# Bank copies ahead of the fp16 halves, and the third and fourth weights prepared in other pairs

### Which function is being tuned?

```python
# attention: q, k, v (2, 8, 768, 64), decayed by lam per head, in blocks of 64
attn_out = _attn_ref(q, k, v, lam)
x = attn_out.transpose(0, 2, 1, 3).reshape(B, S, H * D)        # (2, 768, 512)
# first block
X = np.fft.fft(np.fft.fft(x, axis=1), axis=2)
u = x + np.real(X)
un = (u - mean(u)) / np.sqrt(var(u) + 1e-06)
u = u + np.maximum(un @ w_ch1, 0.0) @ w_ch2                    # 512 -> 2048 -> 512
# second block, with its own weights (the third and the fourth)
xn = (u - mean(u)) / np.sqrt(var(u) + 1e-06) * g_ln
out = u + np.maximum(xn @ w3, 0.0) @ w4                        # 512 -> 2048 -> 512
```

### What was edited?

In a pair from 24 on, TensorE's fourth round and VectorE's first sum wait for three copies instead of four, since ScalarE now copies `zz` out of the bank before the relu on `c2` (which waits for GpSimd's `middle_parts`), not after it. The high half of block 1 of a pair is made in the next pair. The fourth weight's largest magnitudes are taken in pairs 8 and 9, its scale in pair 10, its split in pairs 11 to 18. The third weight's magnitudes are all taken by VectorE, one in each of pairs 10 to 17 through a single buffer, its scale in pair 18, its split in pairs 20 to 27 with two chunks in pair 23 and none in 25. GpSimd does six of the third weight's eight `up_sums` before pair 24 (four before the change) and `scale_rows` after `fourth_sum`. Row statistics, square roots and normalisation stand in other pairs. The order of the SyncE queue follows. The counts of three semaphores that follow from the new order (`turns`, `scales`, `SCALE_ORDER`) are in parts of the diff left out here.

```diff
-TOPS = PAIR + 4
-LARGEST = {8: ((), (), (0,)), 9: ((2,), (4,), (6,)), 10: ((8,), (10,), (12,)), 11: ((14,), (), ())}
-LARGEST_ACT = {8: ((), (), (1,)), 9: ((), (3,), (5,)), 10: ((7,), (9,), (11,)), 11: ((13,), (15,), ())}
-W4_CHUNK = dict(zip(range(13, 21), range(SLOTS)))
-W3_CHUNK = dict(zip(range(22, 30), range(SLOTS)))
+TOPS4, TOPS3 = PAIR + 2, 2 * PAIR + 2
+LARGEST4 = {8: ((), (0,), (2,)), 9: ((), (4,), (6,))}
+LARGEST4_ACT = {8: ((), (1,), (3,)), 9: ((), (5,), (7,))}
+LARGEST3 = dict(zip(range(10, 18), range(SLOTS)))
+W4_CHUNK = dict(zip(range(11, 19), range(SLOTS)))
+W3_CHUNK = {20: (0,), 21: (1,), 22: (2,), 23: (3, 4), 24: (5,), 26: (6,), 27: (7,)}
+SCALE_ORDER = (0, 1, 4, 2, 3)
...
-        sum4, spread4 = [ring[1], ring[0]], part16(96 * KB, 2, 7, HT)
+        sum4, spread4 = ring[0], part16(96 * KB, 2, 7, HT)
         raw3, sum3 = [raw4[0], ring[1], raw4[1]], [ring[0], ring[2], ring[3]]
-        loose = part16(177 * KB, SLOT)
+        loose, raw_max = part16(177 * KB, SLOT), ring[1]
...
-            for j in range(2 * SLOTS):
-                m, c = divmod(j, SLOTS)
-                if j >= 4:
-                    sp.wait_ge((large_done, mag_done[2])[j % 2], (j - 4) // 2 + 1)
-                if m == 0:
-                    load_up(sp, 1, c, ring[j % 4], wmax_in[j % 4])
-                else:
-                    load_down(sp, 1, c, ring[j % 4], wmax_in[j % 4])
+            for c in range(SLOTS):
+                if c >= 4:
+                    sp.wait_ge((large_done, mag_done[2])[c % 2], (c - 4) // 2 + 1)
+                load_down(sp, 1, c, ring[c % 4], wmax_in[c % 4])
+
+            def load_w3_early(c):
+
+                if c > 0:
+                    sp.wait_ge(wred, 3 + c)
+                load_up(sp, 1, c, raw_max, w3max_in)
...
-            sp.wait_ge(mag_done[2], SLOTS)
+            sp.wait_ge(mag_done[2], SLOTS // 2)
+            load_w3_early(0)
             load_w4(0)
             load_w4(1)
-            for k in range(5):
-                flip(2, k)
+            load_w3_early(1)
+            load_w3_early(2)
             for c in range(SLOTS - 1):
+                for k in {0: (0,), 1: (1, 2), 2: (3, 4), 3: (5, 6)}.get(c, ()):
+                    flip(2, k)
                 send_w4(c)
                 if c + 2 < SLOTS:
                     load_w4(c + 2)
-                if c == 0:
-                    for k in (5, 6):
-                        flip(2, k)
+                if c + 3 < SLOTS:
+                    load_w3_early(c + 3)
+            load_w3(1)
             load_w3(0)
-            load_w3(1)
-            load_fold(0)
-            for k in range(3):
-                flip(GROUPS, k)
             send_w4(SLOTS - 1)
             load_w3(2)
+            load_fold(0)
+            for k in (0, 1, 2):
+                flip(GROUPS, k)
             load_fold(1)
-            for k in (3, 4, 5):
+            load_w3(3)
+            for k in (3, 4):
                 flip(GROUPS, k)
-            load_w3(3)
-            flip(GROUPS, 6)
+            load_w3(4)
+            for k in (5, 6):
+                flip(GROUPS, k)
             load_fold(2)
+            load_w3(5)
             load_fold(3)
-            load_w3(4)
-            load_w3(5)
             load_w3(6)
+            load_w3(7)
             load_fold(4)
-            load_w3(7)
...
-                pe.wait_ge(copy_out, 5 * m + 4)
+                pe.wait_ge(copy_out, 5 * m + 3)
                 product(n, a, S4, B22, True, round_done)
...
+                if n == TOPS4:
+                    spread_rows(3, 5)
+                if n == TOPS3:
+                    spread_rows(2, 3)
...
+                if n == TOPS4:
+                    spread_back(3, 5)
+                if n == TOPS3:
+                    spread_back(2, 3)
...
-                    if i == late + 2 and s > 0:
+                    if (s, i) in ((1, 2), (2, 1)):
                         deviation(prep)
...
                 if m > 0:
+                    block_hi(n - 1, 1)
                     block_hi(n - 1, 2)
                     block_hi(n - 1, 3)
-                if prep is not None and i == (0 if s == GROUPS else 2):
-                    deviation(prep)
                 act.wait_ge(round_done, 4 * m + 2)
                 if m == 0:
                     act.wait_ge(z22_out, SEVEN)
                     act.wait_ge(zq_done, 3 * m)
                     act.wait_ge(s_done, 4 * m)
                 nc.scalar.activation(c2, both[:], ACT.Copy, scale=H_SCALE2).then_inc(copy_out, 1)
-                if n in W3_CHUNK:
-                    up_hi(1, W3_CHUNK[n], (0,))
-                act.wait_ge(zq_done, 3 * m + 1)
-                nc.scalar.activation(c2[:, 0:HT], c2[:, 0:HT], ACT.Relu).then_inc(copy_out, 1)
+                for c in W3_CHUNK.get(n, ()):
+                    up_hi(1, c, (0,))
+                if prep is not None and i == 2:
+                    deviation(prep)
                 if prep is not None:
                     for k in X_HI[0].get(i, ()):
                         x_hi(prep, k)
                 if m > 0:
                     act.wait_ge(bl_done, 4 * m - 3)
                 nc.scalar.activation(zz, both[:], ACT.Copy, scale=H_SCALE2).then_inc(copy_out, 1)
-                if n in W3_CHUNK:
-                    up_hi(1, W3_CHUNK[n], (1,))
+                act.wait_ge(zq_done, 3 * m + 1)
+                nc.scalar.activation(c2[:, 0:HT], c2[:, 0:HT], ACT.Relu).then_inc(copy_out, 1)
+                for c in W3_CHUNK.get(n, ()):
+                    up_hi(1, c, (1,))
                 if i == 0 and s > GROUPS:
                     first_sum(s - 1)
                 if prep is not None:
                     act.wait_ge(bl_done, 4 * m)
                 nc.scalar.activation(zs4[:, 0:HT], both[:, 0:HT], ACT.Relu, scale=H_SCALE2).then_inc(copy_out, 1)
                 block_hi(n, 0)
+
+            def last_rows(n):
+
                 block_hi(n, 1)
-
...
-                if n == TOPS:
-                    tops(2, 5)
-                if n == TOPS + 1:
-                    power_of_two(3)
+                if n == TOPS4 + 1:
                     power_of_two(4)
                     dve.wait_ge(grow_in, 16)
                     nc.vector.tensor_scalar(grow, grow, wscale[:, 4:5], None, ALU.mult).then_inc(gs_done, 1)
+                if n == TOPS3 + 1:
                     out_scale(1)
+                if n in LARGEST3:
+                    largest(2, LARGEST3[n])
                 if prep is not None:
                     for k in X_FIRST[late].get(i, ()):
                         x_lo(prep, k)
                 dve.wait_ge(u2_out, n + 1)
                 nc.vector.scalar_tensor_tensor(z[n % 2][:, 1, 0:HT], seventh[:, 0:HT], H_SCALE, u2, ALU.mult,
                                                ALU.add).then_inc(z21_out, 1)
-                for j in LARGEST.get(n, ((),) * 3)[0]:
-                    largest(2 + j // SLOTS, j % SLOTS)
+                if n == TOPS4:
+                    tops(3, 5)
+                if n == TOPS3:
+                    tops(2, 3)
+                for c in LARGEST4.get(n, ((),) * 3)[0]:
+                    largest(3, c)
...
-                    if i == 2 * late:
+                    if i == 2 * late and s < 2:
                         statistics(prep, (0, 1))
-                    if i == 1 and s > 0:
+                    if i == 1 and s == 1:
                         statistics(prep, (2, 3))
-                    if i == late + 2:
+                    if s == 1 and i > 5:
+                        statistics(prep + 1, ((0, 1), (2, 3))[i - 6])
+                    if (s, i) in ((0, 3), (1, 2), (2, 1)):
                         row_scale(prep)
                         if s > 0:
                             normalise(prep, (0, 1))
+                    if (s, i) == (2, 2):
+                        normalise(prep, (2, 3))
...
-                if n == SEVEN - 1:
+                for c in LARGEST4.get(n, ((),) * 3)[2]:
+                    largest(3, c)
+                if n == SEVEN - 3:
                     statistics(GROUPS + 1, (0, 1))
+                if n == SEVEN - 2:
                     statistics(GROUPS + 1, (2, 3))
-                if n == TOPS - 1:
+                if n == TOPS3 - 1:
                     largest_of_all(2)
+                if n == TOPS4 - 1:
                     largest_of_all(3)
                     dve.wait_ge(gT_in, 16)
                     nc.vector.tensor_reduce(wmax[:, 4:5], gT, AX.X, ALU.max,
                                             apply_absolute_value=True).then_inc(wmax_done, 1)
-                if n == TOPS:
+                if n == TOPS4:
+                    walls(3, 5)
+                    power_of_two(3)
+                if n == TOPS3:
+                    walls(2, 3)
                     power_of_two(2)
...
-                dve.wait_ge(copy_out, 5 * m + 4)
+                dve.wait_ge(copy_out, 5 * m + 3)
                 dve.wait_ge(zq_done, 3 * m + 2)
```

(105 more changed lines are left out.)

64 lines of the change are left out of this document (30 added, 34 removed).

### Where does the old version spend its time?

One profiled execution on the slowest core, in us unless ns is written; L12 is line 12 of the kernel. 1 busy time (PEld: TensorE's weight loads), 2 busy tenths in 40 slices (PEclk: granted clock), 3 DMA queues, 4 the chain that ended last, 5 costly groups with the idle time before them and its releaser, 6 DMA issues. The chain is left out here.

```text
span 587.1 us, 11982 instructions
## 1 busy us (share of the span) xinstructions
PE 556.1 (95%) x4474; PEld 432.3 (74%) x4474; DVE 431.3 (73%) x690; ACT 305.9 (52%) x580; POOL 276.2 (47%) x264
## 2 busy tenths in 40 slices
PE   9999999999999999999989997979899999999994
PEld 5999887666666566666556666858788888888884
DVE  3556899798858666677884798877979688684547
ACT  1346576556844545453455456637544456444542
POOL 2669972476300042253765246883344645362123
PEclk9999999999999999999999999979999999999998
DMA  7999890000447874635369633314831636536101
GB/s 261 391 383 375 277 298 4 2 19 2 71 99 204 261 172 98 188 102 171 124 185 268 161 106 100 109 54 133 174 135 63 199 89 184 120 113 196 66 2 73
DMA packets 83563, 88.53 MB, mean 151 GB/s; under 512 B 39978, under 2 KB 65714, under 8 KB 82868
## 3 DMA queue, kind: packets, MB, share of 16 engines
q1 hardware_dynamic: 81156, 83.00, 48.2%
q10 hardware_dynamic: 1872, 3.21, 1.5%
q0 software_dynamic: 480, 1.57, 0.9%
HBM read 64.96 MB, written 13.64 MB: 134 GB/s over the span
## 5 line engine op out<-in xcount | busy, mean ns | idle before, releaser
L791 PE MATMUL bank<-arena 128*128 128x256 f16 x2016 | 258.1, 274 | 19.6 <-ACT arena L1276 8.3
L791 PEld LDWEIGHTS bank<-arena 128*128 128x128 f16 x2016 | 196.0, 98 | 75.5 <-ACT arena L1276 9.8
L812 PE MATMUL bank<-arena 128*128 128x512 f16 x576 | 144.1, 379 | 0.7 <-DVE arena L1675 0.4
L890 PE MATMUL bank<-arena 128*128 128x256 f16 x1008 | 126.0, 274 | 0.0
L890 PEld LDWEIGHTS bank<-arena 128*128 128x128 f16 x1008 | 99.1, 98 | 12.2 <-issue 0.3
L812 PEld LDWEIGHTS bank<-arena 128*128 128x128 f16 x576 | 56.0, 98 | 44.1 <-issue 0.8
L1787 DVE TENSOR_TENSOR arena<-arena 128x512 f16<-128x512 f32 (+1 forms) x72 | 65.2, 932 | 8.0 <-ACT arena L1233 8.0
L1233 ACT ACTIVATE arena<-arena 128x512 f16<-128x512 f32 (+1 forms) x96 | 53.4, 572 | 20.2 <-PE bank L890 9.3
L2153 POOL TENSOR_TENSOR arena<-arena 128x256 f32<-128x256 f32 x24 | 23.9, 998 | 72.3 <-ACT arena L1289 33.4
L1156 ACT ACTIVATE arena<-arena 128x512 f16<-128x512 f32 x48 | 30.2, 629 | 45.8 <-DVE arena L1717 43.1
L1667 DVE SCALAR_TENSOR_TENSOR arena<-arena 128x512 f16<-128x512 f32 x48 | 39.4, 821 | 18.6 <-ACT arena L1156 18.6
(11 more groups left out here) (145 smaller groups left out, 830.1 us busy)
## 6 DMA issues: line engine op xcount, KB each, us to landing
arena<-fold_dram SPq DMA_DIRECT2D x24, 896.0 KB, 5.1
arena<-w SPq DMA_DIRECT2D x48, 256.0 KB, 5.6
arena<-w SPq DMA_DIRECT2D x24, 512.0 KB, 6.3
arena<-attn SPq DMA_DIRECT2D x15, 512.0 KB, 6.9
fold_dram<-arena SPq DMA_DIRECT2D x8, 896.0 KB, 4.6
arena<-attn SPq DMA_DIRECT2D x4, 1024.0 KB, 10.5
out<-arena SPq DMA_DIRECT2D x12, 256.0 KB, 6.0
x_near<-arena ACTq DMA_DIRECT2D x6, 256.0 KB, 6.4
```

Source lines behind the costliest of these rows:

```text
L791: last = nc.tensor.matmul(bank_, wst[:, i, wx, w, kt, :], xs[s % 2][:, x, ux, :, kt, :], start=not started and k == 0, stop=k == 5, skip_g ...
L812: last = nc.tensor.matmul(ops[t][:], hT[n % 2][:, half, hx, t * P:(t + 1) * P], wdn[:, i, wx, half * DM:(half + 1) * DM], start=first and ...
L890: last = nc.tensor.matmul(acc[q][:, HT * t:HT * t + HT], block_[:, P * t:P * t + P], wd2[:, m % 4, wx, SHARE_W[q], :], start=i == 0 and t ...
```

### How long did it take before?

| what | value |
|---|---|
| time, median of 3 | 589.4 us |
| the profiled execution: its time, its span | 588.88 us, 587.1 us |
| PE busy over the span | 556.1 us (95%) |
| DVE / ACT / POOL busy | 431.3 / 305.9 / 276.2 us |
| 300 to 350 us: PE, DVE, ACT, POOL busy of 50 | 47.42, 35.33, 25.86, 20.38 us |
| 350 to 400 us: the same | 41.71, 39.56, 27.19, 38.45 us |
| 450 to 500 us: the same | 49.19, 38.91, 28.07, 25.45 us |
| mean of a matmul 128x256 (L791) | 274 ns (overlapping) |

### What did the forecast say?

The prediction took TensorE, busy 95% of the span, as the bound, so only filling its gaps counts: 589.4 - 8.3 (`zz` waits) - 2.9 (clock) + 1.8 (new waits) = 580.0 us, 8 times in 10 between 575.5 and 586.5 us.

### Did it help?

New time over old: 0.9647, so faster.

The changed kernel takes 568.42 us (median of 4 runs, 567.3 to 569.36) against 589.3 us before; the ratio is 0.9647 with a 95% interval of 0.9627 to 0.9668.

A forecast was written before the change was run, and what follows sets the result against it.

The forecast's parts named there:

- the largest term: Pairs 24 to 27: TensorE's four waits for the copy of `zz`, 8.3 us in all, all taken as gained.
- The step that put 8.3 us on the order of two instructions: Pairs 24 to 27: with the copy of `zz` ahead of the relu, GpSimd's chain no longer reaches TensorE; 8.3 us gained.
- The term of 2.9 us for the clock: Around the longest `zz` wait: without the gap TensorE's granted clock should hold, gaining 2.9 us.
- the DMA wait of 2.3 us at the start of stage 4 stays: Start of stage 4: TensorE's 2.3 us wait for a DMA remains, so nothing is gained there.
- The term of 1.8 us given back: Two scale exchanges and around pair 23, which has two chunks: small new waits cost 1.8 us.
- The way to the other side: Third weight's loads 2 us late in eight pairs, ahead of `z21` on VectorE: TensorE loses 16 us, 594 us; slower 0.08.

### Why was the prediction wrong?

The forecast was 580.0 us, between 575.5 and 586.5 us; measured were 568.42 us. It had the direction right, and the size of the largest term too, but gave that term to the wrong cause and left out half of the gain.

**The main cause.** TensorE's next round needs sums that pass through ScalarE, VectorE and GpSimd, each of which works through its stream in order, and before the change all three carried other work at the same pairs: pairs 24 to 28 took 58.4 us where an undisturbed run of them takes 45.9 us, and 45.2 us after. The 13.2 us came from taking that work out of the streams of several engines at once. Runs that put one part back into the changed kernel show that none of these can be spared: with four of GpSimd's weight sums after pair 23 instead of two, the kernel took 574.5 us (ratio 0.9702 to the kernel before beside it, where the whole change has 0.9647; 5.5 us more than the changed kernel from pair 0 on) and pair 28 15.06 us instead of 9.17 us; with the next rows' square root and normalisation again in pair 24, it took 574.22 us (ratio 0.9734; 3.6 us more) and pair 24 15.02 us instead of 8.69 us. The second stop is longer than what the same work cost before (pair 24 took 10.50 us there), since VectorE now has two weight chunks in the pair ahead of it. And none of the three parts that were added to the kernel before, which took 589.1 to 589.7 us beside these runs, made it faster: 588.95 us with the copy of `zz` ahead of the relu, 591.51 us with `scale_rows` behind `fourth_sum`, 589.13 us with the rows normalised late besides. With the copy first the wait moved on to the next copy; with the other two it stayed with the copy of `zz`, in fewer and longer waits with the rows late. Two of GpSimd's weight sums fewer after pair 23, alone in the kernel before, was not tried, so how much that part gives by itself stays open. The page "PSUM — Partial Sum Buffer" of the Trainium skill, section "Engine vs sequencer instructions", calls the queues of ScalarE, VectorE and GpSimd "strict FIFO"; by that rule a copy stands still for whatever is ahead of it, and the trace agrees: with the rows normalised again in pair 24, the copy of `c2` started only after a square root that had waited 6.58 us for VectorE.

**The step that put 8.3 us on the order of two instructions** said that the copy of `zz` needs nothing of GpSimd, so that with the copy ahead of the relu the chain no longer reaches TensorE. The first half is true, the second was wrong. (The waits lie in pairs 25 to 28; the forecast had them in pairs 24 to 27.) The copy ahead alone left the time at 588.95 us against 589.68 us, ratio 0.9987 (0.9951 to 1.0023): TensorE's 8.3 us of waits for `zz` became 6.9 us of waits for `zs4`, whose place is behind the relu and behind VectorE's sums, and both need GpSimd's `middle_parts`. In the changed kernel the order does matter: with the old order put back it took 575.58 us (ratio 0.9751), and from pair 0 on 5.8 us more; yet 0.9 us of it lie in pairs 24 to 28 and 2.5 us in pair 29, where GpSimd is late once. An order lets one late result be passed by; it does not make up for an engine that is late in every pair.

**The term of 2.9 us for the clock** was right in kind and in size. Before, the granted clock was 0.50, the level of 1.2 GHz, for 5.7 us after the wait of 4.1 us in pair 28 (388.93 to 394.65 us), which costs 2.9 us; 4.1 and 2.9 us are the 7.0 us by which that pair was longer than after. After, the granted clock is 1.00 there. Waits for all copies in pairs 24 to 28 (9.5 us: 8.3 us for `zz`, 1.2 us for `c1` and `c2`, which the forecast left out) and clock together make 12.4 of the 13.2 us; another 0.7 us is that pairs 24 and 25 now take 8.69 and 8.94 us. 11.2 us were forecast.

**The step "the DMA wait of 2.3 us at the start of stage 4 stays"** failed. It went, with 4.2 us in pairs 30 to 35 and 1.6 us in pairs 36 to 46. The transposing DMAs that bring the next rows waited for VectorE's low halves, which stood behind the block halves. With block 1's halves alone put back, pair 32 lost 1.3 us again and the profile 1.9 us from pair 0 on. Of the 1.3 us of pairs 33 to 35, 1.0 us also went in the kernel before when the last group's rows were normalised one pair later. That the rest (pairs 33 and 41, 0.8 us each, in part made up by the pairs behind them) came of VectorE's moved `middle_sums` was not tried.

**The term of 1.8 us given back**, for new waits at the two scale exchanges and around pair 23, was all that the forecast had for the pairs before 24, and they gained 3.6 us instead. Pairs 18 and 19, where the exchange for the third weight now lies, do take 1.3 us over the pace; pair 23, with its two chunks, took 10.42 us before and after. Pairs 8 to 14 read 0.6 us longer, which is less than kernels with the same code differ by there (69.5 to 70.8 us for that of before), and pairs 21 to 23 0.4 us. But pairs 15 to 20 gained 4.6 us. TensorE's waits there were in the profile of before as "issue" (3.7 us, three times), a label without an engine, and so were left out. The longest, 1.9 us in pair 19, ended when ScalarE had made a copy that stood behind halves of the rows of stage 3, for which ScalarE had waited 6.2 us for GpSimd's `scale_rows`; the other two stood behind halves of the fourth weight. With only the rows of stage 3 prepared in their old pairs, pairs 15 to 20 took 67.4 us instead of 59.9 us and the kernel 576.22 us (ratio 0.9746); how much of the 4.6 us is the rows' and how much the earlier split of the fourth weight's is not separated. The one loss of size was one for which the forecast had nothing, pair 29 with 1.7 us, where the late normalisation and `scale_rows` now come right ahead of GpSimd's block sums of the next rows: with the normalisation again in pair 24, pair 29 took 9.22 us.

The sum of what was missed: 13.2 instead of 11.2 us in pairs 24 to 28 (2.0), the early pairs 3.6 instead of -1.8 us (5.4), 5.8 us in pairs 30 to 46, less 1.7 us in pair 29, together 11.5 of the 11.6 us between 580.0 and 568.42 us.

**The way to the other side**, the third weight's reductions on VectorE coming late through one buffer, happened once and did not reach TensorE as such a wait. The first of the eight loads, in pair 10, came 2.9 us late in VectorE's stream:

```profile
196.43 1.22 DVE L1437 TENSOR_REDUCE arena<-arena 128x1 f32<-128x1024 f32 x1 [2.86 <-DMA arena<-w]
```

From 199.6 to 210.3 us VectorE then worked without a gap, and TensorE waited 1.6 us for its sum `z22` in pair 11. The other seven reductions waited for no load: pairs 12 to 17 keep 9.4 to 9.8 us each, and no wait for a DMA is left in TensorE's waits.

### What carries over to other kernels?

When the engine that bounds a kernel waits for a ring of others, a wait that names one of them is not yet its price: ask which wait would come next if this one were gone, and add up the work of every engine of the ring within the same pair. Moving an instruction behind a neighbour in a full stream moves nothing; moving it to a pair where the engine idles does. Parts of such a change cannot be valued one by one from the kernel before: the order of the copies, and the late normalisation together with the moved `scale_rows`, changed the time by -0.1% and 0.0% there, and taking the order or the late normalisation out of the changed kernel costs 1.2% and 0.8% of its span from pair 0 on.

### What did the runs show of the hardware?

The same instruction of GpSimd, a sum of 128x256 fp32 (the first of `up_sums`, L1993 of the kernel before), took between 0.72 and 2.24 us within one execution, with a median of 1.05 us. The page "GPSIMD Engine Reference" of the Trainium skill, section "1. Specifications", has GpSimd's way to SBUF shared with VectorE, with contention for instructions of VectorE that have two SBUF inputs. The spread agrees with that, but no run here separated it; whoever sums GpSimd's work from its shortest times sums too little.

The granted clock of TensorE fell from its 2.4 GHz level to that of 1.2 GHz in part of the stretch behind a single wait of 4.49 us (mean 0.83 over the 10 us that hold it, with the rows normalised in pair 24) and behind one of 2.4 us (mean 0.83, with the old order of relu and copy put back), and stayed at 1.00 around one of 1.6 us. The length of the wait alone does not tell: with the copy of `zz` first in the kernel before, it stayed at 1.00 in both stretches around a wait of 3.9 us, and fell behind one of 2.7 us later (0.83). The changed kernel has no longer wait than that from pair 0 on.
